# The first triangular solve of a delta-rule scan, split by columns between VectorE and GpSimd

## The edit

The first solve is split by columns of the inverse. VectorE solves columns 0 to 27, for which it starts at row 27; GpSimd solves columns 28 to 31 over all rows 31 to 1, in single operations, on its own semaphore chain (`sol_link`). What waited for the first solve (`solved`) now waits for three increments, two of VectorE and one of GpSimd. The later solves count on from the new state of `sol_link`. The release of the large matmuls of line 738 moves from the multiplies of row 7 to the end of row 9, counted on VectorE's shorter chain.

```diff
+POOL_COLS = 28
-def substitute(eng, ops, link_sem, at, b, f, tmps, solved, aside=None):
+def substitute(eng, ops, link_sem, at, b, f, tmps, solved, aside=None, cols=(0, HALF)):
...
-    for r in range(HALF - 1, 0, -1):
-        cut = (r + HALF + 1) // 2
+    left, right = cols
+    for r in range(right - 1, 0, -1):
+        start = max(r, left)
+        cut = (start + right + 1) // 2
...
-        parts = [(r, HALF)] if len(tmps) == 1 else [(r, cut), (cut, HALF)] if cut < HALF else [(r, HALF)]
+        parts = [(start, right)] if len(tmps) == 1 else [(start, cut), (cut, right)] if cut < right else [(start, right)]
...
             def solve(g):
-                at = (2 * HALF - 1) * (g - 1)
+                at = (2 * HALF - 3) + (2 * HALF - 1) * (g - 1)
...
             pool.wait_ge(s.units_ready, 2)
-            pool.wait_ge(s.solved, 2)
+            pool.wait_ge(s.dve_link, 2)
+            pool.wait_ge(s.blocks_ready, 1)
+            substitute(pool, nc.gpsimd, s.sol_link, 0, d.sol_b, d.sol_f, (d.sol_tmp[:],), s.solved, cols=(POOL_COLS, HALF))
+            pool.wait_ge(s.solved, 3)
             split_low(0)
...
-            pe.wait_ge(s.dve_link, 2 + 4 * 24)
+            pe.wait_ge(s.dve_link, 4 + 4 * 18)
...
-                    dve.wait_ge(s.solved, g + 1)
+                    dve.wait_ge(s.solved, g + 2)
...
-                dve.wait_ge(s.solved, i + 2)
+                dve.wait_ge(s.solved, i + 3)
...
-            substitute(dve, nc.vector, s.dve_link, 2, d.sol_b, d.sol_f, (d.relu[:, 0:256], d.sq[:, 0:256]), s.solved, second_norms)
+            substitute(dve, nc.vector, s.dve_link, 2, d.sol_b, d.sol_f, (d.relu[:, 0:256], d.sq[:, 0:256]), s.solved, second_norms, (0, POOL_COLS))
```

## The program it belongs to

```python
for t in range(S):                       # k_n: k normalised, state: D x D per head
    y[:, :, t] = einsum('bhd,bhde->bhe', q[:, :, t], state)
    v_old = einsum('bhde,bhd->bhe', state, kt)
    state = state + bt * einsum('bhd,bhe->bhde', kt, vt - v_old)
x = y as (tokens, 384)
h = maximum(x @ w_in, 0);  x = (h * h) @ w_out
out = maximum(maximum(x @ w1, x @ w2), x @ w3) @ w_out2
```

## The kernel as it stood

| what | value |
|---|---|
| median of 3 runs | 891.19 us (890.81 to 891.24) |
| profiled execution: its own time, its span | 890.73 us, 888.9 us |
| busy share of the span: PE, DVE, ACT, POOL | 94%, 51%, 35%, 28% |
| granted TensorE clock, mean | 0.969 |
| first solve on VectorE: first multiply, first transpose behind it | 21.05 us, 42.44 us |
| the chain that ended last: PE, DVE, issue | 85%, 8%, 3% |

### One profiled run, no edit

How to read it: one execution, slowest core, us unless ns; L and a number is a source line. 1 busy time by engine, 2 the same in 40 slices (tenths; PEclk the granted TensorE clock), 3 DMA queues, 4 the chain that set the end, 5 groups by cost and what they waited for, 6 DMA issues and landing times.

```text
span 888.9 us, 22550 instructions
## 1 busy us (share of the span) xinstructions
PE 838.3 (94%) x9930; PEld 704.7 (79%) x9930; DVE 453.9 (51%) x676; ACT 310.6 (35%) x668; POOL 245.9 (28%) x362
## 2 busy tenths in 40 slices
PE   2577999899999999999999999999999999999998
PEld 2366878778877887788878888878989888898988
DVE  6976688766556655665455444343232232313231
ACT  7753453352235223522352335331222221212211
POOL 4088059418801880188000006220000000000000
PEclk8577999999999999999999999999999999999999
DMA  9818224314221422131212071120200101020001
GB/s 223 194 40 179 64 67 133 64 56 116 70 59 56 115 70 61 56 90 42 60 47 82 17 190 36 54 71 1 71 1 27 44 10 63 1 72 1 35 1 36
DMA packets 43938, 59.46 MB, mean 67 GB/s; under 512 B 8448, under 2 KB 28160, under 8 KB 43840
## 3 DMA queue, kind: packets, MB, share of 16 engines
q1 hardware_dynamic: 41664, 53.99, 22.7%
q10 hardware_dynamic: 2176, 4.03, 1.6%
HBM read 47.28 MB, written 9.44 MB: 64 GB/s over the span
## 4 chain that ended last, share of the span: by engine, by line
PE 85%; DVE 8%; issue 3%; ACT 2%; DMA 1%; ACTq 0%; POOL 0%; SPq 0%; DVEq 0%; POOLq 0%
PE psum L75 25%; PE psum L79 24%; PE psum L76 24%; PE psum L654 2%; PE psum L551 2%; PE psum L695 2%; PE psum L648 1%; PE psum L592 1%; DVE sq L1076 1%; DVE wout L888 1%; PE psum L602 1%; DVE sol_f L118 1%; PE psum L597 1%; PE psum L577 1%; DVE x_lo L1064 1%
## 5 line engine op out<-in xcount | busy, mean ns | idle before, releaser
L1076 DVE TENSOR_TENSOR sq<-relu 128x512 f32<-128x512 f32 x96 | 75.3, 785 | 121.9 <-ACT relu L1277 121.5
L79 PE MATMUL psum<-x_lo,wb 128*128 128x512 f32 x324 | 126.1, 389 | 0.0
L76 PE MATMUL psum<-x_hi,wb 128*128 128x512 f32 x324 | 126.1, 389 | 0.0
L75 PE MATMUL psum<-x_hi,wb 128*128 128x512 f32 x324 | 126.0, 389 | 0.0
L1277 ACT ACTIVATE relu<-psum 128x512 f32<-128x512 f32 x96 | 57.4, 598 | 184.1 <-PE psum L79 184.0
L75 PE MATMUL psum<-x_hi,win 128*128 128x512 f32 x288 | 116.0, 403 | 4.8 <-ACT relu L1277 4.7
L75 PE MATMUL psum<-sq_hi,wout 128*128 128x512 f32 x288 | 115.3, 400 | 1.4 <-DVE sq_lo L1081 1.0
L79 PE MATMUL psum<-x_lo,win 128*128 128x512 f32 x288 | 113.4, 394 | 3.3 <-DVE x_lo L1064 3.3
L76 PE MATMUL psum<-x_hi,win 128*128 128x512 f32 x288 | 113.0, 392 | 0.0
L79 PE MATMUL psum<-sq_lo,wout 128*128 128x512 f32 x288 | 112.6, 391 | 0.0
L76 PE MATMUL psum<-sq_hi,wout 128*128 128x512 f32 x288 | 112.6, 391 | 0.0
(11 more groups left out here) (134 smaller groups left out, 1291.9 us busy)
## 6 DMA issues: line engine op xcount, KB each, us to landing
qa<-in_qT SPq DMA_DIRECT2D x24, 192.0 KB, 3.9
v_t<-in_vn SPq DMA_DIRECT2D x12, 384.0 KB, 3.5
nz<-in_kn SPq DMA_DIRECT2D x24, 192.0 KB, 4.6
x2T<-x SPq DMA_DIRECT2D x6, 768.0 KB, 4.2
x_raw<-x2T SPq DMA_DIRECT2D x6, 768.0 KB, 4.4
out_dram<-o_t SPq DMA_DIRECT2D x24, 192.0 KB, 1.9
kz<-in_kT SPq DMA_DIRECT2D x22, 192.0 KB, 3.7
raw_wb<-in_w SPq DMA_DIRECT2D x18, 192.0 KB, 4.2
```

Source lines behind the costliest of these rows:

```text
L75: nc.tensor.matmul(out, lhs_hi, rhs_hi, start=first, stop=False)
L76: nc.tensor.matmul(out, lhs_lo, rhs_hi, start=False, stop=False)
L79: return nc.tensor.matmul(out, lhs_hi, rhs_lo, start=False, stop=last)
L1076: nc.vector.tensor_tensor(d.sq[:], d.relu[:], d.relu[:], ALU.mult).then_inc(s.sq_ready, 1)
```

## Expected

TensorE bounds most of the span, but the first solve lies before it on a serial chain; +2.2 us GpSimd's chain, +2.5 loss beside VectorE, +1.3 clock, in sum +6 us: 897.2 us, range 893.0 to 903.5.

## On the chip

New time over old: 1.0044, so close to no change.

| | median | ratio to before, 95% interval |
|---|---|---|
| before | 891.22 us | |
| after | 895.12 us | 1.0044 [1.0026, 1.0061] |

The kernel became 3.9 us slower. (The front of this document gives the median of three earlier runs of the kernel before, 891.19 us; a fourth run makes it 891.22.) The profiled execution of the changed kernel took 894.65 us, with a span of 892.7 us.

What follows compares the result with a forecast made beforehand.

Steps and rivals of the forecast that it cites:

- GpSimd's own chain: First solve, columns 28 to 31 on GpSimd: 31 steps take 24 us against 21.4 for VectorE alone; +2.2 us after slack.
- the law: GpSimd's time per solve step of two dependent instructions: about 0.56 us fixed and 0.0037 us per element.
- The way to the other side: GpSimd's fixed part shrinks to 0.4 us; it ends near 40 us, kernel about 889 us; chance of faster 0.06.
- What GpSimd loses to VectorE: First solve: GpSimd slowed by VectorE's small operations running without a gap beside it, put at 2.5 us.
- What VectorE loses to GpSimd: First solve: no term for a loss; VectorE, with 3,604 elements and 16 instructions fewer, ends some 4.5 us earlier.
- The clock: First x block on TensorE: warm-up matmuls end earlier, so it may start below its 0.96 clock; 1.3 us.
- the slack: Before the first x block: warm-up matmuls end 0.3 us after the transpose, so that much delay is free.
- The path: First solve to x block: what the solve gains or loses beyond 0.3 us goes straight into the end.
- its rival: Same as The way to the other side: GpSimd's fixed part 0.4 us, kernel about 889 us; chance of faster 0.06.

## Review

### Why the prediction was right

**The main cause.** The change gave four of 32 columns of the first inverse to GpSimd and made the transpose wait for both engines. GpSimd needed 24.8 us for its four columns, where VectorE alone had needed 21.4 us for all 32. The transpose started 25.03 us after the solve began instead of 21.39, and the kernel went from 891.22 to 895.12 us, 3.9 us or 0.44% slower. The serial length of GpSimd's part is the larger share: with VectorE's part left out it still took 23.27 us, and the kernel 893.34 (the kernel before, run beside it, 891.39). With GpSimd's part left out instead, and ScalarE's row sums moved out of the way, the kernel took 887.34 us (the kernel before, run beside it, 891.79). Neither the clock of TensorE nor the row sums explain the loss (below).

**GpSimd's own chain: right.** The prediction read two steps of a later GpSimd solve (0.67 us at 31 elements, 1.05 at 135), made 0.56 us fixed and 0.0037 us per element of it, and had 24 us for 31 steps. Alone it took 23.27 us, 0.7 less. The steps fit the law within a few hundredths, down to the narrowest (L115 is the multiply; timeline of the run without VectorE's part):

```profile
43.75 0.20 POOL L115 TENSOR_TENSOR sol_tmp<-sol_b,sol_f 128x8 f32<-128x8 f32 x1
...
44.31 0.20 POOL L115 TENSOR_TENSOR sol_tmp<-sol_b,sol_f 128x4 f32<-128x4 f32 x1
```

The step of 8 elements took 0.56 us (the law says 0.59), that of 104 elements 0.92 (0.94). The way to the other side that the prediction named, a fixed part of 0.4 us, did not happen: in the kernel after, 62 instructions of 0.20 to 0.43 us, each with about 0.08 us to the next, can't be hidden behind one another, since each waits for the one before.

**What GpSimd loses to VectorE: right in kind, too large.** The prediction put 2.5 us on it, from one subtract of 1.25 us beside a busy VectorE. It was 1.5 us, 24.80 against 23.27. The subtract it went by was no like case: it ran beside one VectorE product of 768 elements (0.96 us), not beside instructions of 0.2 us as in the solve.

**What VectorE loses to GpSimd: missed.** The prediction let VectorE end some 4.5 us earlier. That is what happens without GpSimd beside it (16.45 us, 5 us less), but beside it VectorE took 22.81 us, longer than for the whole solve. It loses about 1.75 ns for each element that GpSimd moves: 16.45, 18.19 and 22.81 us beside 0, 992 and 3,604 elements. An element moved away saves it only about 0.9 ns (a multiply of 126 elements is followed by the next instruction after 0.20 us, one of 30 after 0.11). The miss cost the forecast nothing, since GpSimd ended 2.2 us later still; that was luck, for the prediction had no term for it. It matters for the conclusion: with GpSimd on columns 0 to 15, where it was done 10 us before VectorE, VectorE still took 22.26 us. The split is not only badly balanced; each element moved costs more than it brings.

**The clock: wrong term.** The prediction put 1.3 us on a lower clock of the first x block, because the large matmuls that run ahead of it (the warm-up) end earlier. The clock did fall, to 0.50, behind 6.2 us in which TensorE was idle, and the block took 3.46 us instead of 2.32; but from the transpose's start to the first feed-forward matmul it was 41.5 us before and after. With the warm-up released later the block took 2.21 us, two products behind it took 1.1 us more, and the kernel took 895.67 us. And in a variant of the kernel before, with only VectorE's temporaries moved to PSUM, the block took 3.47 us at clock 0.50 and the kernel 891.07 us. Of the 1.3 us some 0.2 is left: from the start of the x block to the first feed-forward matmul it was 39.26 us before, 39.49 after and 39.47 in that variant.

**The sum.** Forecast were +2.2 us for GpSimd's chain behind the slack, +2.5 for its loss to VectorE and +1.3 for the clock, +6.0 in all; 3.9 were measured. Too high were the clock (by 1.1), the loss (1.0) and the chain (0.6: 23.27 less 21.39 is 1.9, and the prediction had 2.5), 2.7 in all. The profiles also have 0.7 us that the sum lacked: 0.2 by which GpSimd began behind VectorE, and 0.5 by which this profile's solve began later, which is scatter between profiles. The 2 us by which the forecast of 897.2 was high are the net of these.

**The path: right for a longer solve only.** The prediction said that what the solve gains or loses beyond 0.3 us of slack goes straight into the end. For the loss that held; for a gain it does not, so its rival, GpSimd done near 40 us and the kernel at 889, would by the next run have failed even with so fast a GpSimd. With GpSimd's columns left out altogether the transpose began at 38.06 instead of 42.44 us and the kernel still took 891.33 us: ScalarE summed the squares of later rows until 48.3 us before it evicted (copied out of PSUM) the first x block. In the profile of the kernel before it was free only 0.1 us before the first half of the block was there. With the sums put behind the last g eviction as well, the same shortened solve gave 887.34 us. The change lengthened the solve, so it did not meet this bound; moving the sums in the changed kernel gave 895.48 us.

### What to carry to other kernels

The length of a serial chain of small dependent instructions is set more by its number of steps than by its elements: cutting columns leaves every step in place, and here GpSimd, with 0.56 us to its smallest step of two instructions, needed as long for one column (21.72 us) as VectorE beside it for thirty-one. Before work goes to GpSimd beside a busy VectorE, count what VectorE pays: with both inputs in SBUF it lost 1.5 to 1.75 ns per GpSimd element here, 0.73 with one input of every second instruction in PSUM. And before a chain is shortened, see when the next engine behind it was free; here the answer was 0.1 us earlier, so a solve 4.4 us shorter was worth nothing until ScalarE's order was changed too.

### What the runs showed of the hardware that was not expected

- The two engines do not share the loss evenly: in the kernel after VectorE lost 6.4 us (22.81 against 16.45) and GpSimd 1.5 (24.80 against 23.27).
- A temporary in PSUM cost VectorE nothing in instructions of 15 to 136 elements (21.27 us against 21.39 for the solve), and took 3.7 us of its 6.4 us loss away.
- In the profile of the kernel before, TensorE's granted clock was 0.50 from 21.0 to 44.7 us, in that of the kernel after 1.00 over the same stretch, though the same products are formed; the three large matmuls ahead of the x block took 5.46 us in the former and 2.81 in the latter. The kernel before with VectorE's temporaries in PSUM had 1.00 as well, and the time of the kernel before (891.04 us against 890.73 in the profiled runs). What decided the level is open; the time did not follow it. The stretch of the large matmuls, the kernel before first, then the kernel after (columns as in the table by stages above):

```profile
39.20:44.70 5.50, 5.47 (x10) 1.93 (x12) 5.47 (x28) 5.50 (x52) 2.15 (x2) 0.50 0.89 203
```

```profile
39.20:44.70 5.50, 2.81 (x6) 1.06 (x6) 5.18 (x34) 5.50 (x49) 4.22 (x17) 1.00 0.89 197
```
